# Attention and two feed-forward layers on one core: twelve places for the lead's loads, a range test on GpSimd, a deeper lead pipeline, a last tile turned by pair

### What does this kernel compute?

```python
scores = scale * np.matmul(q, k.transpose(0, 1, 3, 2))
is_global = pos[None, :] < int(n_global)            # n_global = 8
is_local = (rel >= 0) & (rel < int(n_local))        # n_local = 96
keep = is_global | is_local
dist = np.where(is_global & ~is_local, float(n_local), np.abs(rel).astype(np.float32))
scores = scores + (-slopes[:, None, None] * dist[None, :, :])[None, :, :, :]
scores = np.where(keep, scores, -1000000000.0)
a = np.exp(scores - np.max(scores, axis=-1, keepdims=True))
a = a / (np.sum(a, axis=-1, keepdims=True) + 1e-09)
x = np.matmul(a, v)                                 # then 1536 tokens x 512
r = np.maximum(x @ w_in, 0.0)                       # 512 x 2048
x = (s * (r * r) + b) @ w_out                       # 2048 x 512
r = np.maximum(x @ w_in2, 0.0)
y = (r * r) @ w_out2
```

### Which lines change?

The query, key and value loads of the lead get twelve (queries and keys) and eight (values) places instead of four, the former partly inside the buffer of the feed-forward weights; the first four pairs are loaded ahead of the branch. The range test moves from VectorE to GpSimd. The tables of the first bias are made with fewer operations and ahead of the branch, the tables of the window bias behind the first scores, and half of that bias moves from GpSimd to VectorE. In the lead, transposes follow the scores by two pairs (one before) and value products by three (two before), and there are fewer products on zeros that only keep TensorE at work. The last tile of the lead is transposed pair by pair, and the products of the first feed-forward step are interleaved with that.

```diff
+        PLACES = 12
+
+        def place(n):
+            return n if n < PLACES else n - PLACES if n < LED else HP
+
+        def led_qk(n):
+            c = place(n)
+            return qk_raw[:, c] if c < HP else w_raw[:, 2 * HP + c - HP, 0:QC + KCOL]
+
+        def led_columns(n):
+            return QC + KCOL if n >= SP_PAIRS else QC + WIN
+
+        def led_values(n):
+            return values[:, n % (2 * HP)]
...
-            def load_values(n, j, columns=VC):
-
-                wait(sp, pv_ready, n - 3)
-                sp.dma_start(values[:, j, 0:columns], v_in[bass.ds(n, 1), :, 0:columns]
-                             .rearrange("o p n -> (o p) n")).then_inc(v_loaded[j], 16)
+            def load_values(n, j, after_lead):
+
+                wait(sp, pv_ready, n - 2 * HP + 1 if after_lead else n - 3)
+                sp.dma_start(values[:, j], v_in[bass.ds(n, 1)].rearrange("o p n -> (o p) n")).then_inc(v_loaded[j], 16)
 
             def load_led(n):
 
-                j = n % 4
-                columns = QC + KCOL if n >= SP_PAIRS else QC + WIN
-                wait(sp, scores_ready, n - 3)
-                sp.dma_start(qk_raw[0:D, j, 0:columns], qk_in[n, :, 0:columns]).then_inc(lead_loaded[j], 16)
-                load_values(n, j, VC if n >= SP_PAIRS else VC // 2)
+                if n >= PLACES:
+                    sp.wait_ge(scores_ready, n - PLACES + 1)
+                sp.dma_start(led_qk(n)[0:D, 0:led_columns(n)], qk_in[n, :, 0:led_columns(n)]
+                             ).then_inc(lead_loaded[place(n)], 16)
+
+            def load_led_values(n):
+
+                wait(sp, pv_ready, n - 2 * HP + 1)
+                columns = VC if n >= SP_PAIRS else VC // 2
+                sp.dma_start(led_values(n)[:, 0:columns], v_in[n, :, 0:columns]
+                             ).then_inc(led_v_loaded[n % (2 * HP)], 16)
...
+            for n in range(HP):
+                load_led(n)
+            for n in range(2, HP):
+                load_led_values(n)
             cover = windows_cover(sp)
             with sp.If(cover):
-                for n in range(LED + 1):
+                for n in range(HP, LED + 1):
                     load_led(n)
-                    if n % 2 and n >= LED - 7:
-                        load_weights(0, 0, (n - (LED - 7)) // 2)
+                    load_led_values(n)
+                    if n > LED - HP:
+                        load_weights(0, 0, n - (LED - HP) - 1)
...
             pe.wait_ge(zeros_ready, 1)
-            keep_clock(12)
+            keep_clock(9)
...
+
                 for n in range(LED + 1):
                     led_score_products(n, s_bank[n % 2])
-                    if n % HP == 2 and n > HP:
+                    if n % HP == HP - 1 and n > HP:
                         close(n // HP - 1)
                     if n >= 2:
-                        weigh(n - 2)
-                    if n >= 1:
-                        turn(n - 1)
+                        turn(n - 2)
                     else:
-                        keep_clock(8)
+                        keep_clock(3)
+                    if n >= 3:
+                        weigh(n - 3)
+
+                turn(LED - 1)
+                weigh(LED - 2)
+                pe.wait_ge(rows_ready, LED - 2)
+                pe.wait_ge(xt_lo_done, LEAD - 1)
+                for k in range(2):
+                    last = turn_rows(k, ps_h[:, 1])
+                last.then_inc(xk_ready, 1)
                 weigh(LED - 1)
                 turn(LED)
-                close(LEAD - 1)
+                pe.wait_ge(rows_ready, LED - 1)
+                turn_rows(2, ps_y[:, 0]).then_inc(xk_ready, 1)
+                pe.wait_ge(win_hi_done, 1)
+                pe.wait_ge(win_lo_done, 1)
+                pe.wait_ge(xk_hi_done, 1)
+                for k in range(2):
+                    up_part(win_hi, x_hi, k, start=(k == 0))
+                    up_part(win_lo, x_hi, k)
+                pe.wait_ge(xk_lo_done, 1)
+                for k in range(2):
+                    up_part(win_hi, x_lo, k)
+                pe.wait_ge(rows_ready, LED)
+                turn_rows(3, ps_h[:, 1]).then_inc(xt_ready, 1)
+                pe.wait_ge(xk_hi_done, 2)
+                up_part(win_hi, x_hi, 2)
+                up_part(win_lo, x_hi, 2)
+                pe.wait_ge(xk_lo_done, 2)
+                up_part(win_hi, x_lo, 2)
+                pe.wait_ge(xt_hi_done, LEAD)
+                up_part(win_hi, x_hi, 3)
+                up_part(win_lo, x_hi, 3)
+                pe.wait_ge(xt_lo_done, LEAD)
+                up_part(win_hi, x_lo, 3, stop=True).then_inc(h_ready, 1)
...
-                    up(u, s, g, j)
+                    if begun or not attention:
+                        up(u, s, g, j)
...
+            for n in range(2):
+                act.dma_start(led_values(n)[:, 0:VC // 2], v_in[n, :, 0:VC // 2]).then_inc(led_v_loaded[n], 16)
...
                 for n in range(LED + 1):
-                    if n >= 1:
-                        copy_led(n - 1)
+                    if n % HP == HP - 1 and n > HP:
+                        split_xt_hi(n // HP - 1, ps_h[:, 1])
+                    if n >= 2:
+                        copy_led(n - 2)
                     exponentials(n, n, P if n < SP_PAIRS else WIN)
-                    if n % HP == 2 and n > HP:
-                        split_xt_hi(n // HP - 1, ps_h[:, 1])
+                copy_led(LED - 1)
                 split_first_win_hi()
+                act.wait_ge(xk_ready, 1)
+                split_xk_hi(0, ps_h[:, 1], 2).then_inc(xk_hi_done, 1)
+                act.wait_ge(xk_ready, 2)
+                split_xk_hi(2, ps_y[:, 0], 1).then_inc(xk_hi_done, 1)
                 copy_led(LED)
-                split_xt_hi(LEAD - 1, ps_h[:, 1])
+                act.wait_ge(xt_ready, LEAD)
+                split_xk_hi(3, ps_h[:, 1], 1).then_inc(xt_hi_done, 1)
...
+            nc.vector.memset(gate[:, 3:4], 0.0)
+            link(nc.vector.tensor_scalar(ahead, table_dist[:, 0:P], 0.0, FAR, ALU.is_lt, ALU.mult))
+            link(nc.vector.tensor_tensor(table_dist[:, 0:P], table_dist[:, 0:P], ahead, ALU.add))
...
+            nc.vector.scalar_tensor_tensor(n_val[:], n_f[:, 2:4], 4294967296.0, n_f[:, 0:2], ALU.mult, ALU.add
+                                           ).then_inc(n_ready, 1)
+            dve.wait_ge(n_ready, 1)
...
                 vec = nc.vector
 
-                link(vec.scalar_tensor_tensor(first_mask, table_dist[:, 0:P], n_local, past, ALU.is_lt, ALU.mult))
-                vec.tensor_copy(table_mask[:, 0:P], first_mask)
-                link(vec.tensor_copy(local_first, first_mask[:, 0:NGC]))
-
-                vec.tensor_scalar(table_mask[:, P:P + NGC], key, n_global, None, ALU.is_lt)
-                link(vec.scalar_tensor_tensor(first_mask[:, 0:NGC], key, n_global, local_first, ALU.is_lt, ALU.max))
-
-                vec.tensor_tensor(more_first, first_mask[:, 0:NGC], local_first, ALU.subtract)
-                link(vec.tensor_tensor(first_dist[:, 0:NGC], table_dist[:, 0:NGC], local_first, ALU.mult))
-                vec.tensor_copy(first_dist[:, NGC:], table_dist[:, NGC:P])
+                vec.tensor_scalar(first_dist, table_dist[:, 0:P], n_local, None, ALU.min)
+                link(vec.tensor_scalar(is_global, key, n_global, None, ALU.is_lt))
+                link(vec.scalar_tensor_tensor(first_mask, table_dist[:, 0:P], n_local, is_global, ALU.is_lt, ALU.max))
                 link(vec.tensor_scalar(first_mask, first_mask, 1.0, -DROPPED / SCALE, ALU.subtract, ALU.mult))
-                link(vec.scalar_tensor_tensor(first_dist[:, 0:NGC], more_first, n_local, first_dist[:, 0:NGC],
...
             def build_tables():
                 vec = nc.vector
-                vec.tensor_scalar(table_dist[:, P:P + NGC], key, 0.0, n_local, ALU.mult, ALU.add)
-                link(vec.tensor_scalar(table_mask[:, P + NGC:], table_dist[:, P + NGC:], n_local, None, ALU.is_lt))
+                vec.tensor_copy(table_mask[:, P:P + NGC], is_global[:, 0:NGC])
+                vec.tensor_scalar(table_dist[:, P:P + NGC], key[:, 0:NGC], 0.0, n_local, ALU.mult, ALU.add)
+                vec.tensor_scalar(table_mask[:, P + NGC:], table_dist[:, P + NGC:], n_local, None, ALU.is_lt)
+                link(vec.tensor_scalar(table_mask[:, 0:P], table_dist[:, 0:P], n_local, None, ALU.is_lt))
+                link(vec.tensor_copy(table_dist[:, 0:P], first_dist))
                 vec.tensor_scalar(table_mask, table_mask, 1.0, -DROPPED / SCALE, ALU.subtract, ALU.mult
                                   ).then_inc(masks_ready, 1)
+
+            def window_bias(j):
+                dve.wait_ge(masks_ready, 1)
+                for h in (2 * j, 2 * j + 1):
+                    made = nc.vector.scalar_tensor_tensor(bias_all[:, h], table_dist, -slopes[h] / SCALE, table_mask,
+                                                          ALU.mult, ALU.add)
+                link(made)
...
```

(187 more changed lines are left out.)

4 lines of the change are left out of this document (removed).

### Where does the old version spend its time?

One profiled execution on the slowest core, in us unless ns is written; L12 is line 12 of the kernel. 1 busy time (PEld: TensorE's weight loads), 2 busy tenths in 40 slices (PEclk: granted clock), 3 DMA queues, 4 the chain that ended last, 5 costly groups with the idle time before them and its releaser, 6 DMA issues.

```text
span 640.2 us, 10341 instructions
## 1 busy us (share of the span) xinstructions
PE 626.6 (98%) x3092; PEld 521.3 (81%) x3092; DVE 306.5 (48%) x749; ACT 312.2 (49%) x563; POOL 305.6 (48%) x247
## 2 busy tenths in 40 slices
PE   8889999999999999999999999999999999999997
PEld 5768888888888888887888878888888888888886
DVE  7556776665787665554333343232233333333332
ACT  4555555555555554545444454444454444444442
POOL 5314654455376555544444444444444444444442
PEclk9999999999999999999999999999999999999999
DMA  3789444223222222012222310000010000100001
GB/s 89 204 255 252 144 134 132 68 75 88 68 67 68 67 73 69 0 34 69 97 98 98 99 38 0 1 0 0 0 68 1 0 0 0 66 0 0 0 0 66
DMA packets 20035, 41.38 MB, mean 65 GB/s; under 512 B 3040, under 2 KB 9312, under 8 KB 20000
## 3 DMA queue, kind: packets, MB, share of 16 engines
q1 hardware_dynamic: 19568, 40.89, 21.8%
q10 hardware_dynamic: 432, 0.07, 0.1%
HBM read 37.80 MB, written 3.15 MB: 64 GB/s over the span
## 4 chain that ended last, share of the span: by engine, by line
PE 96%; issue 1%; DVE 1%; DMA 1%; ACT 1%; SPq 0%; DVEq 0%; ACTq 0%
PE ps_h L466 14%; PE ps_y L499 14%; PE ps_h L476 14%; PE ps_h L471 14%; PE ps_y L493 14%; PE ps_y L491 13%; PE ps_b L440 4%; PE ps_b L427 3%; PE ps_y L440 2%; PE ps_s L418 1%; PE ps_s L416 1%; PE ps_h L451 1%; PE ps_s L402 1%; PE ps_y L402 1%; PE ps_y L427 1%
## 5 line engine op out<-in xcount | busy, mean ns | idle before, releaser
L1095 POOL TENSOR_TENSOR wout_lo<-w_raw,wout_hi 128x512 fp32r<-128x512 f32 x96 | 124.9, 1301 | 189.1 <-ACT wout_hi L720 189.1
L1004 DVE TENSOR_SCALAR g_hi<-square,gate 128x512 fp32r<-128x512 f32 x96 | 67.8, 706 | 282.4 <-ACT square L754 282.4
L491 PE MATMUL ps_y<-g_hi,wout_hi 128*128 128x512 f32 x384 | 150.3, 391 | 0.0
L493 PE MATMUL ps_y<-g_hi,wout_lo 128*128 128x512 f32 x384 | 149.7, 390 | 0.0
L1089 POOL TENSOR_TENSOR win_lo<-w_raw,win_hi 128x512 fp32r<-128x512 f32 x96 | 125.4, 1307 | 4.6 <-ACT win_hi L659 4.6
L748 ACT ACTIVATE relu<-ps_h 128x512 f32<-128x512 f32 x96 | 57.5, 599 | 120.3 <-PE ps_h L476 120.2
L720 ACT CAST wout_hi<-w_raw 128x512 fp32r (+1 forms) x96 | 59.7, 621 | 109.1 <-PE ps_y L499 106.5
L499 PE MATMUL ps_y<-g_lo,wout_hi 128*128 128x512 f32 x384 | 106.4, 398 | 0.9 <-DVE g_lo L1011 0.9
L466 PE MATMUL ps_h<-x_hi,win_hi 128*128 128x512 f32 (+1 forms) x384 | 106.2, 398 | 0.7 <-ACT x_hi L679 0.7
L1077 POOL TENSOR_TENSOR k_lo<-qk_raw,qk_hi 128x512 fp32r<-128x512 f32 x31 | 46.1, 1487 | 122.8 <-DVE qk_hi L788 122.8
L476 PE MATMUL ps_h<-x_hi,win_lo 128*128 128x512 f32 (+1 forms) x384 | 103.4, 391 | 0.7 <-issue 0.7
(11 more groups left out here) (84 smaller groups left out, 473.5 us busy)
## 6 DMA issues: line engine op xcount, KB each, us to landing
w_raw<-w_in SPq DMA_DIRECT2D x32, 512.0 KB, 3.7
qk_raw<-qk_in SPq DMA_DIRECT2D x71, 192.0 KB, 3.3
values<-v_in SPq DMA_DIRECT2D x40, 132.0 KB, 2.1
out<-tables SPq DMA_DIRECT2D x8, 256.0 KB, 2.5
qk_raw<-qk_in SPq DMA_DIRECT2D x8, 128.0 KB, 2.8
out<-work SPq DMA_DIRECT2D x4, 256.0 KB, 2.1
values<-v_in SPq DMA_DIRECT2D x8, 66.0 KB, 2.2
ident<-ident_in ACTq DMA_DIRECT2D x1, 64.0 KB, 1.9
```

What stands on the lines that cost most here:

```text
L491: nc.tensor.matmul(ps_y[:, k, 0:n], wout_hi[:, j % 2, k * P:(k + 1) * P], g, start=bank_read is not None, stop=False)
L493: nc.tensor.matmul(ps_y[:, k, 0:n], wout_lo[:, j % 2, k * P:(k + 1) * P], g, start=False, stop=False)
L1004: nc.vector.tensor_scalar(g_hi[:, j % 2, 0:size], squares, s_gate, b_gate, ALU.mult, ALU.add).then_inc(g_hi_done, 1)
L1095: nc.gpsimd.tensor_tensor(wout_lo[:, j % 2], raw[:, CT:], wout_hi[:, j % 2], ALU.subtract).then_inc(wout_lo_done, 1)
```

### How long did it take before?

| | before |
|---|---|
| time, median of 3 runs (range) | 644.08 us (643.67 to 645.3) |
| the profiled execution: time, span | 641.98 us, 640.2 us |
| granted TensorE clock, mean (full speed is 1) | 1.0 |
| TensorE matmuls busy | 626.6 us (98%) |
| weight loads busy | 521.3 us (81%) |
| VectorE, ScalarE, GpSimd busy | 306.5, 312.2, 305.6 us |
| TensorE busy from 200 to 640 us | 434.87 of 440 us |
| chain that ended last | 96% TensorE |

### What happened to the run time?

The kernel now needs 0.77% more time.

The changed kernel takes 647.68 us (median of 8 runs, 644.23 to 649.42), the kernel before 643.5 us in the same set (8 runs): a ratio of 1.0077, 95% interval 1.0052 to 1.0103. It is slower by 0.8%, where 642.0 us, a little faster, had been forecast. The profiled execution of the kernel after (649.39 us) is one of its two longest, so what it shows lost is more than the median lost.

What follows compares the result with a forecast made beforehand. TensorE was taken as the bound, almost without a gap behind the lead, so only waits in the lead count. Terms -1.8 - 0.5 - 3.4 - 1.9 + 1.2 + 4.3 = -2.1 gave 642.0 us, range 638.8 to 644.7.

Steps and rivals of the forecast that it cites:

- Behind the lead TensorE is busy, so the lead's loss or gain reaches the end whole: After the lead of about 50 us: TensorE busy 434.87 of the last 440 us, so lead changes carry through.
- The gains at the start, from fewer products on zeros, from the loads and at the lead's end: In the lead: -1.8 us for earlier first scores, -0.5 for fewer fills, -3.4 for loads, -1.9 at its end.
- A 4.3 us wait at the lead's end: Ahead of the first feed-forward products: TensorE idles for win_lo, made after k_lo of pair 17, +4.3 us.
- Twelve places and one more pair of distance: Mid-lead: removes load waits at scores of pairs 9, 10, 14 and a 0.5 us wait for exponentials, -3.4 us.
- The window tables hold the fourth scores back by 1.2 us: Early lead: VectorE builds the window tables between the first two scores, holding pair 3 back, +1.2 us.
- the case against the forecast: Lead's end: idleness slows TensorE's clock, costing 3.6 us, and early gain shrinks: 646.2 us; slower by over 0.3%, chance 0.10.
- the likeliest case: Whole kernel: the summed lead gains and losses, -2.1 us, giving 642.0 us, with no slower clock counted.
- Full clock behind a forecast 4 us of idleness: Lead's end: the sum counted 4.3 us of idle TensorE and no slower work behind it.

Runs made afterwards that it cites:

- the three orders mended: The changed kernel with first win_lo ahead of k_lo, closes behind turn and weigh, window tables ahead of the branch: 634.7 us, ratio 0.9881 to the kernel before.

### Why was the prediction wrong?

The forecast was 642.0 us, between 638.8 and 644.7; the kernel took 647.68 us. The main cause: the change makes TensorE wait at three places, 11.2 us in the profiled execution (5.0 at the three closes, the transposes of a finished tile's rows; 4.0 ahead of the first feed-forward products; 2.2 at the fourth scores), and behind the longest of these waits the granted clock drops to half, which costs 5.3 us more. Filling the waits with products on zeros, and changing nothing else, took the kernel from 1.0077 to 0.9995 of the time before. Mending the three orders that make the waits took it to 0.9881 (634.7 us beside 642.12). Each difference of ratios here is uncertain by 2 to 3 us.

Point by point:

- **Behind the lead TensorE is busy, so the lead's loss or gain reaches the end whole.** Right to within 1 us. The first feed-forward step was done 8.3 us later than before and the profiled execution ended 7.4 us later; with the three orders mended the step was done 6.2 us earlier and the end came 7.2 us earlier. About 1 us was gained behind the lead both times, which the forecast did not have.
- **The gains at the start, from fewer products on zeros, from the loads and at the lead's end: 7.6 us in all.** The start is right: the first scores came at 5.76 us (5.6 forecast, 7.42 before), and no scores of a full pair waited for a load. For the sum there is only the kernel with the three orders mended, 642.12 - 634.7 = 7.4 us shorter than before. That it comes so near is partly luck, since that kernel still waits 3.1 us in the lead, and about 1 us of the 7.4 was gained behind it.
- **A 4.3 us wait at the lead's end, since GpSimd makes the low part of pair 17's keys (k_lo) ahead of that of the first weight (win_lo).** Right: 3.99 us, by the forecast chain. With win_lo made first, and nothing else changed, the wait was gone, the first scores of pair 17 came 6.2 us earlier in the profiled execution, and the kernel fell by 5.9 us.
- **Twelve places and one more pair of distance take 3.4 us of waits away in the middle, and the sum puts nothing in their place.** This step failed. It looked at when the loads land and when the exponentials are done, and not at when the rows of a tile are divided. The division moved from two pairs behind the scores to four, and the close from the third round behind a tile to the fourth; so the last division of a tile now comes in the very round of the close, behind the bias of that round's scores. Three closes wait 1.3, 2.0 and 1.65 us. With the close moved behind the transposes and value products of its round they wait 1.1 us together, and the kernel is 5.6 us shorter than the change; the clock is part of that.
- **The window tables hold the fourth scores back by 1.2 us.** Undersized: 2.2 us. Of the six operations three took 0.72 to 0.85 us, beside GpSimd's zeroing of the new places in pieces of 0.76 us; away from the zeroing, operations of these sizes take 0.23 us (128x128) and 0.29 us (128x256, in the kernel before). The Trainium skill (SBUF — State Buffer, "SBUF: two separate sides") says that VectorE, in operations that use its second pair of ports, and GpSimd take turns on that pair, one being blocked for the other's whole instruction. The trace agrees as far as it goes: the slow operations took about one piece of zeroing each, and reads of the scores' bank beside the zeroing kept their 0.28 to 0.29 us. Moving the operations ahead of the branch alone gained nothing that the runs show (1.0076).
- **The clock.** It stood only in the case against the forecast, as 5 us of work at half rate behind the wait at the lead's end, for 3.6 us. In the profiled execution there were three such stretches, and the likeliest case should have had the one that it had itself priced. Full clock behind a forecast 4 us of idleness was the second failed step; filling all the waits gave back 5.3 us.

The steps of the measured ratio, in us of some 642: -7.6 with the orders mended (0.9881), +7.3 for the waits (up to 0.9995, at full clock) and +5.3 for the slow clock (up to 1.0077) make +5.0.

What stays open: how much of the change each of its parts gives by itself was not tried, why the clock falls behind a wait of 2 us in one execution and not in another is not shown, and the longer executions of the kernel with only its tables moved were not profiled.

### What carries over to other kernels?

When a pipeline is made one stage deeper, list for every consumer which round its last producer now falls into, and what stands ahead of that producer on its own engine. Here a consumer moved by one round and its producer by two, and it waited 5.0 us, though no buffer was short. Do not price an idle stretch of TensorE at its length alone: here the slow work behind 11.2 us of waits cost 5.3 us more. Test that price by filling the stretch with products on zeros, which changes nothing else. When a change of several parts loses, mend the orders it disturbed before it is dropped: here 7.4 us of gain lay under 12.6 us of loss.

### What did the runs show of the hardware that was not expected?

- A wait of about 2 us halves the clock in one execution and not in another. The close of pair 11 waited 2.01 us in the change, and the clock read 0.50 from 30 to 35 us; it waited 2.01 us in the kernel with the window tables moved, and the clock stayed at 1.00 from 25 to 35 us. The spread of the runs goes with it: the eight runs of the change lie between 644.23 us at a mean clock of 0.994 and 649.42 us at 0.986. As an estimate, a difference of 0.008 in the mean clock over some 648 us is the work of 5.2 us at full speed, and 5.2 us is the difference of the two times.
- The granted clock reads 1.00 over the first 5 us of the kernel with its waits filled, though the products on zeros take 0.41 us each there (nine in 3.67 us) and 0.23 us later in the same execution (16 in 3.62 us). Ahead of its first change that column does not show the rate; the durations do.
